# One kernel, attention and two expert layers: 416 slots and a stationary w2 in the second layer, split weights in a ring

## The chip, the cores and the metric

One core of one Trainium2 chip runs the whole program in one launch. The metric is the device time of an execution in microseconds, the median of several. TensorE (PE), VectorE (DVE), ScalarE (ACT), GpSimdE (POOL) and SyncE (SP) run their own instruction streams and meet at semaphores. Times inside the program are from one profiled execution.

## The reference, cut to what matters

```
x  = bucketed attention(q, k, v)          # 2 x 8 heads of 768 x 64, rows become 1536 tokens x 512
# layer one (top 1 of 8 experts), then layer two (top 2 of 8 experts), both:
h = np.maximum(x[mask] @ w1[e], 0.0)      # w1[e]: 512 x 1024
out[mask] += gate[mask, None] * (h @ w2[e])   # w2[e]: 1024 x 512
```

In layer two each of the 1536 tokens goes to two experts. Counted from the reference's inputs, its eight experts get 386, 404, 368, 376, 389, 374, 397 and 378 tokens; those of layer one get 172 to 219.

## The kernel before, in words

Attention takes the first 272 us. Then each layer does a routing (it gives every token a slot in a table of token numbers, `ids`) and goes through its eight experts. An expert has a *macro* of fixed size, 224 slots in layer one and 384 in layer two, and a loop of *rest tiles* of 128 slots (`rest`, run between `r0` and `r1` of `rest_before`) for tokens that the macro has no room for.

A macro on PE (line 1342) is an up-projection and a down-projection. All matmuls are split into a high and a low part (hi x hi, hi x lo, lo x hi). Up has w1 stationary and x moving: 8 blocks of 128 hidden rows, 12 matmuls each, 96 of 384 columns in layer two (two blocks share a bank in layer one). ACT (line 645) writes the high part of relu(h), DVE (line 1011) the low part, both transposed, hidden rows on the partitions. Down has the hidden block stationary and w2 moving: 24 matmuls of 512 columns for every 128 slots, three such tiles in layer two, two in layer one. DVE scales a finished tile by its gates (in layer two it adds what the token has already got, `pv_in`), POOL scatters it to DRAM. During down PE also turns the next expert's x (`x_macro`, four transposes for 128 slots), ACT and DVE split it.

POOL gathers x (`xm`), gates (`gate_m`) and, in layer two, the y of before (`ym`), 128 rows an instruction. SP loads the weights, chunks of 512 KB, eight per expert, into a ring `raw` of four; a chunk's place is free once ACT has copied its high part (line 633) and DVE has taken its low part (line 1000). There are two full sets of split weights, `w_hi[E % 2]` and `w_lo[E % 2]`; in macro e ACT and DVE split all eight chunks of the next expert, one or two ahead of each relu block:

```
act.wait_ge(s["ym_ps"], MT * e)
for i in range(KF // FC):
    split(E + 1, *range(FC * i, FC * (i + 1)))
    a.activation(hT_hi[...], ..., ACT.Relu)
```

The order of each engine is the order in which the code issues; no planner moves anything.

Of the kernel before, what the change touches and what calls it, by code (L numbers as in the profile page):

```python
# [15 lines left out]
def attention_moe_kernel(nc, qT, kT, v, proj, expert_emb, tau, m1_w1, m1_w2,  # L16
# [21 lines left out]
    TWX = MTX * P  # L38
# [10 lines left out]
    RING = NCH // 2  # L49

    ctx = ExitStack()
    with ctx:
# [83 lines left out]
        assert place[0] <= arena_x  # L136
        place[0] = arena_x
        x_sb = sb("x_sb", [P, NT, DM])
        emb, junk_e = sb("emb", [NX, DM])[:], sb("junk_e", [NX, DM])[:]

        place[0] = arena_x
        hT_hi, hT_lo = (sb(f"hT_{n}", [P, KF, TWX], f32r) for n in ("hi", "lo"))
        xTm_hi, xTm_lo = (sb(f"xTm_{n}", [P, KD, TWX], f32r) for n in ("hi", "lo"))
        xm = [sb(f"xm{h}", [P, DM]) for h in range(2)]
        xr = sb("xr", [P, DM])
        ym = [sb(f"ym{h}", [P, DM]) for h in range(2)]
        yr = sb("yr", [P, DM])
        xm.append(xm_last)
        ym.append(ym_last)
        moe_end = place[0]  # L150
        place[0] = arena_x
        hTr_hi, hTr_lo = (sb(f"hTr_{n}", [P, KF, P], f32r) for n in ("hi", "lo"))
        xTr_hi, xTr_lo = (sb(f"xTr_{n}", [P, KD, P], f32r) for n in ("hi", "lo"))
        hid = sb("hid", [P, F])

# [49 lines left out]
        LS = []  # L205
        for L in range(2):
            LS.append({n: sem(f"{n}_l{L}") for n in (
                "idx_m", "xm_in0", "xm_in1", "xm_in2", "xm_ps", "xm_hi", "xm_lo", "up_ps", "up_hi", "up_lo", "ym_ps", "ym_ev",
                "ym_out0", "ym_out1", "ym_out2", "idx_x", "idx_y", "g_in", "gr_in", "pv_in", "pr_in", "xr_in", "xr_ps", "xr_hi", "xr_lo", "h_ps", "h_ev", "hT_ps", "hT_hi",
                "hT_lo", "yr_ps", "yr_ev", "yr_out")})  # L210
# [5 lines left out]
        H0, HT = 0, (2, XTM)  # L216
# [40 lines left out]
        X_AT = ((0, 2), (0, 6), (1, 3))  # L257

        def x_bank(e, h):
            return (XTM, YR, XTR)[h] if e == 0 else XTM  # L260
# [10 lines left out]
        def _(sp):  # L271
# [69 lines left out]
        def _(pool):  # L341
# [49 lines left out]
            def experts(L, x_rows, y_rows):  # L391
# [66 lines left out]
                if L:  # L458
                    landed(NX, r0)
# [986 lines left out]
```

## Time and profile before

| | us |
|---|---|
| median of 3 runs | 869.43 (869.26 to 869.64) |
| profiled execution, device time | 867.25 |
| its span, first to last instruction | 865.5 |
| PE busy | 808.1 (93% of the span) |
| DVE, ACT, POOL busy | 506.9, 418.8, 253.7 |

The span is read in stages: attention to 272, routing of layer one to 293, its experts to 480, routing of layer two to 525, its experts to 858, then the last scatter. A matmul's recorded duration overlaps the next one's, so what a row of matmuls costs is its length in the chain of waits divided by their number, not the duration of one.

### The profile page before, as it was taken

The numbers are of one execution on the slowest core, as the hardware profiler recorded it, in microseconds if no ns is written. First come the engines' busy times: TensorE is split into PE (matmuls) and PEld (weight loads), VectorE is DVE, ScalarE is ACT, GpSimd is POOL, SyncE is SP. The second block draws the span as 40 slices with busy tenths as digits, with TensorE's granted clock in tenths as the row PEclk, the third lists the DMA queues.
The fourth block names the chain that finished last, engine by engine and source line by source line (L and its number), as shares of the span: only waits on it lengthen the run. The fifth ranks groups of instructions, "written<-read, shape, count | busy, mean of one in ns | idle before, by whom it ended". The sixth has DMA issues, their size and how long they took to land.

```text
span 865.5 us, 13123 instructions
## 1 busy us (share of the span) xinstructions
PE 808.1 (93%) x4815; PEld 654.9 (76%) x4815; DVE 506.9 (59%) x861; ACT 418.8 (48%) x684; POOL 253.7 (29%) x256
## 2 busy tenths in 40 slices
PE   7799999999997789999999838999999999999996
PEld 5566566666665779889989738788799897989795
DVE  6688777878868756566666266344265362636221
ACT  6677777777786544445554125143244251525110
POOL 2000000000002523334332306444456474536231
PEclk6899999999999899999999969999999999999999
DMA  6424322030004667676676406435275582545111
GB/s 193 178 74 143 124 77 98 27 149 23 26 2 139 202 201 242 227 236 237 234 240 211 170 7 207 143 97 184 76 243 169 170 275 79 159 146 159 51 38 37
DMA packets 50857, 123.19 MB, mean 142 GB/s; under 512 B 10689, under 2 KB 13505, under 8 KB 50656
## 3 DMA queue, kind: packets, MB, share of 16 engines
q1 hardware_dynamic: 36160, 87.22, 30.4%
q0 software_dynamic: 12032, 28.56, 10.2%
q10 hardware_dynamic: 2592, 6.44, 2.0%
q8 instruction: 45, 0.74, 0.4%
q14 instruction: 28, 0.23, 0.1%
HBM read 109.34 MB, written 17.92 MB: 147 GB/s over the span
## 4 chain that ended last, share of the span: by engine, by line
PE 82%; DVE 8%; DMA 5%; ACT 2%; issue 1%; POOL 0%; SPq 0%; POOLq 0%; DVEq 0%; ACTq 0%
PE ps L1338 27%; PE ps L1356 22%; PE ps L1146 9%; PE ps L1169 8%; PE ps L1155 7%; DMA raw<-in_moe_w 3%; PE ps L1384 3%; PE ps L1310 2%; PE ps L1200 2%; PE ps L1123 1%; DVE w_lo L1000 1%; DVE row_low L782 1%; DMA xm<-x_tokens,ids 1%; ACT w_hi L633 1%; PE ps L1280 1%
## 5 line engine op out<-in xcount | busy, mean ns | idle before, releaser
L633 ACT ACTIVATE w_hi<-raw 128x1024 fp32r<-128x1024 f32 x120 | 125.4, 1056 | 99.0 <-PE ps L1338 75.5
L1000 DVE TENSOR_TENSOR w_lo<-raw,w_hi 128x1024 fp32r<-128x1024 f32 x120 | 145.6, 1225 | 43.0 <-ACT w_hi L633 42.4
L1356 PE MATMUL ps<-xTm_hi,w_hi 128*128 128x224 f32 (+1 forms) x512 | 155.8, 304 | 2.9 <-ACT xTm_hi L621 2.9
L1356 PE MATMUL ps<-xTm_hi,w_lo 128*128 128x224 f32 (+1 forms) x512 | 155.7, 304 | 0.0
L1356 PE MATMUL ps<-xTm_lo,w_hi 128*128 128x224 f32 (+1 forms) x512 | 155.7, 304 | 0.0
L1338 PE MATMUL ps<-w_hi,hT_hi 128*128 128x512 f32 x320 | 129.1, 403 | 1.5 <-DVE hT_lo L1011 1.5
L1338 PE MATMUL ps<-w_hi,hT_lo 128*128 128x512 f32 x320 | 125.5, 392 | 0.0
L1338 PE MATMUL ps<-w_lo,hT_hi 128*128 128x512 f32 x320 | 125.2, 391 | 0.0
L782 DVE TENSOR_REDUCE row_low<-ps 128x1 f32<-128x768 f32 x96 | 91.7, 955 | 44.9 <-PE ps L1146 44.3
L1146 PEld LDWEIGHTS ps<-K,Q 128*128 128x128 f32 (+1 forms) x384 | 68.2, 198 | 59.0 <-issue 35.7
L505 ACT ACTIVATE probs<-ps,exp_in 128x768 f32<-128x768 f32 x96 | 95.1, 991 | 18.6 <-DVE exp_in L786 18.5
L1146 PE MATMUL ps<-K,Q 128*128 128x512 f32 (+3 forms) x384 | 97.4, 377 | 4.6 <-DVE back_w L848 2.9
L1356 PEld LDWEIGHTS ps<-xTm_hi,w_hi 128*128 128x128 f32 x512 | 97.2, 190 | 3.9 <-ACT xTm_hi L621 3.3
L1356 PEld LDWEIGHTS ps<-xTm_lo,w_hi 128*128 128x128 f32 x512 | 97.2, 190 | 0.5
L1356 PEld LDWEIGHTS ps<-xTm_hi,w_lo 128*128 128x128 f32 x512 | 97.2, 190 | 0.0
L1155 PE MATMUL ps<-ident,probs 128*128 128x128 f32 x576 | 82.8, 280 | 1.4 <-ACT probsT L512 0.9
L512 ACT ACTIVATE probsT<-ps 128x512 f32<-128x512 f32 x96 | 57.0, 594 | 51.1 <-PE ps L1155 49.8
L645 ACT ACTIVATE hT_hi<-ps 128x384 fp32r<-128x384 f32 (+1 forms) x96 | 48.6, 507 | 65.5 <-PE ps L1356 65.5
L462 POOL IOTA iota_tile<- 128x1032 f16 x2 | 2.4, 1208 | 258.6 <-PE ps L1146 258.6
L1169 PE MATMUL ps<-probsT,v 128*64 128x384 f32 x360 | 75.9, 515 | 0.0
L1155 PEld LDWEIGHTS ps<-ident,probs 128*128 128x128 f32 x576 | 65.7, 142 | 13.5 <-issue 11.4
L1338 PEld LDWEIGHTS ps<-w_hi,hT_hi 128*128 128x128 f32 x320 | 60.4, 189 | 13.8 <-DVE hT_lo L1011 3.0
(225 smaller groups left out, 1107.9 us busy)
## 6 DMA issues: line engine op xcount, KB each, us to landing
raw<-in_moe_w SPq DMA_DIRECT2D x128, 512.0 KB, 4.8
rows_K<-in_k SPq DMA_DIRECT2D x7, 768.0 KB, 4.5
rows_Q<-in_q SPq DMA_DIRECT2D x7, 768.0 KB, 6.1
v<-in_v SPq DMA_DIRECT2D x8, 384.0 KB, 3.4
out<-xr ACTq DMA_DIRECT2D x1, 3072.0 KB, 16.4
x_sb<-x_tokens SPq DMA_DIRECT2D x12, 256.0 KB, 5.0
x_tokens<-x_sb ACTq DMA_DIRECT2D x1, 1536.0 KB, 5.1
x_tokens<-x_sb ACTq DMA_DIRECT2D x2, 768.0 KB, 4.7
```

The source lines that it names most:

```text
L505: a.activation(probs[s % 2][:], ps[:, sc:sc + 2, :].rearrange("p a n -> p (a n)")[:, 0:S], ACT.Exp, bias=exp_in[:, s % 2, 1:2], scale=exp_ ...
L512: a.activation(probsT[hf][:, 0:NA, head, cq * P:(cq + 1) * P], ps[:, PTA, 0:NA * P].rearrange("p (c n) -> p c n", n=P), ACT.Copy).then_inc ...
L633: a.activation(w_hi[E % 2][:, c, :], raw[:, c % RING, :], ACT.Copy).then_inc(split_hi, 1)
L645: a.activation(hT_hi[:, FC * i:FC * (i + 1), PAD:TW], ps[:, n % UP_BANKS, 0:FC * TW].rearrange("p (k n) -> p k n", n=TW)[:, :, PAD:], ACT. ...
L782: v_.tensor_reduce(lows[:, 1:2], ps[:, sc:sc + 2, :].rearrange("p a n -> p (a n)")[:, 0:S], AX.X, ALU.min)\
L1000: v_.tensor_tensor(w_lo[E % 2][:, c, :], raw[:, c % RING, :], w_hi[E % 2][:, c, :].bitcast(f32), ALU.subtract).then_inc(split_lo, 1)
L1146: last = te.matmul(ps[:, bank, 0:hi - lo], opd[a_][b][0:rows, head, cq * P:(cq + 1) * P], opd[b_][b][0:rows, head, lo:hi], start=(i == 0), ...
L1155: last = te.transpose(ps[:, bank, i * P:(i + 1) * P], probs[s % 2][:, kc * P:(kc + 1) * P], ident[:])
L1169: last = te.matmul(ps[head * D:(head + 1) * D, OB, 0:HALF * P], vv[b][:, head, kc, :], probsT[hf][:, kc, head, :], start=(kc == 0), stop=( ...
L1338: last = te.matmul(ps[:, bank, :], x_[:, fc, cols], w_[par][:, c, w], start=(fc == 0 and i == 0), stop=(fc == KF - 1 and i == 2))
L1356: last = te.matmul(ps[:, n % UP_BANKS, j * TW + PAD:(j + 1) * TW], w_[par][:, kk, f], x_[:, kk, PAD:TW], start=(kk == 0 and m == 0), stop= ...
L1384: last = te.matmul(ps[:, H0 + hf, :], x_[:, kk, :], w_[par][:, kk, w], start=(kk == 0 and i == 0), stop=(kk == KD - 1 and i == 2))
```

## The change

Layer two's macros get 416 slots in four tiles; the first 96 of 512 places are padding, so the first tile holds 32 tokens. Its down-projection is turned round: w2 is stationary and the hidden block moves, four groups (128 output columns each) of 24 matmuls of 416 columns. The result is y transposed; ACT copies each group into `yT`, PE turns it back with four transposes into four banks (`y_back`), and DVE scales the four tiles at the start of the next expert. The rest tiles stay in the code, moved behind the next expert's first up block. Split weights become a ring of twelve chunks (`SLOTS`): an expert's w2 is split in its own up-projection, the next expert's w1 in its down-projection, in both layers. POOL's loop in layer two is written out anew. The load of x for layer two's routing keeps its place behind layer one's output but stands four weight chunks earlier in SP's queue; two more buffers are cleared at the start.

```diff
-    MTS, CAPS = (2, 3), (224, 384)
+    MTS, CAPS = (2, 4), (224, 416)
+    SLOTS = NCH + NCH // 2
...
-        arena_x = arena + 4 * NCH * CW * 4
-        w_hi = [at(f"w_hi{i}", [P, NCH, CW], f32r, arena + 2 * i * NCH * CW * 4) for i in range(2)]
-        w_lo = [at(f"w_lo{i}", [P, NCH, CW], f32r, arena + (2 * i + 1) * NCH * CW * 4) for i in range(2)]
+        wide, part = NCH * CW * 4, SLOTS // 3 * CW * 4
+        hi_at = [arena + (2 * wide + (i - NCH) * CW * 4 if i >= NCH else i * CW * 4) for i in range(SLOTS)]
+        w_hi = [at(f"w_hi{i}", [P, CW], f32r, hi_at[i]) for i in range(SLOTS)]
+        w_lo = [at(f"w_lo{i}", [P, CW], f32r, hi_at[i] + (part if i >= NCH else wide)) for i in range(SLOTS)]
+        arena_x, arena_h = arena + 2 * (wide + part), arena + 4 * wide
...
+        H0, HTS, YRS = 0, ((2, XTM), (XTM, 6)), (YR, 7)
+        UP_TWO, Y_TWO = (2, 5, 6), (0, 1, 3, 7)
...
+        def hi_of(E, c):
+            return w_hi[(NCH * E + c) % SLOTS]
+
+        def lo_of(E, c):
+            return w_lo[(NCH * E + c) % SLOTS]
+        def x_part_of(L, t, bank, h):
+            wide = ps[:, bank, :].rearrange("p (k n) -> p k n", n=P)
+            if L == 0:
+                return t[:, :, h * P:(h + 1) * P], wide
+            pad = PADS[1]
+            return (t[:, :, h * P - pad:(h + 1) * P - pad], wide) if h else (t[:, :, 0:P - pad], wide[:, :, pad:])
...
-                    if E == NX + 1 and c == RING:
+                    if E == NX + 1 and c == 0:
                         load_x2()
...
+                if L:
+                    for e in range(NX + 1):
+                        if 0 < e < NX - 1:
+                            macro_x(e + 1, rest_before(pool, L, e + 1))
+                        if e:
+                            r1 = rest_before(pool, L, e)
+                            if e > 1:
+                                wait(s["xr_in"], 16 * (r0 + e - 1))
+                            rest_x(r0 + e - 1, r0, r0 + MT * e)
+                            for h in range(MT):
+                                wait(s["ym_ev"], MT * (e - 1) + h + 1)
+                                scatter(y_rows, column(e - 1, h), ym[h][:], s[f"ym_out{h}"])
+                            rest_tiles(pool, r0, r1, lambda r: rest(e - 1, r))
+                            r0 = r1
+                        if e < NX:
+                            macro_y_ready(e, r0)
+                    landed(NX, r0)
+                    return
...
-                def split(E, *chunks):
+                    high(s["xr_ps"], k + 2, xTr_hi[:], bank_of(XTR), s["xr_hi"])
+
+                def split(E, c):
                     if E < 2 * NX:
-                        for c in chunks:
-                            act.wait_ge(raw_in[c % RING], raw_count(E, c))
-                            a.activation(w_hi[E % 2][:, c, :], raw[:, c % RING, :], ACT.Copy).then_inc(split_hi, 1)
-
-                def macro(e, r0):
-                    E = e + NX * L
-                    if e:
-                        act.wait_ge(s["ym_ps"], MT * e)
-                        act.wait_ge(s["yr_ps"], r0 + 1)
-                    for i in range(KF // FC):
-                        if E:
-                            split(E + 1, *range(FC * i, FC * (i + 1)))
-                        n = KF // FC * e + i
-                        act.wait_ge(s["up_ps"], n + 1)
-                        a.activation(hT_hi[:, FC * i:FC * (i + 1), PAD:TW],
-                                     ps[:, n % UP_BANKS, 0:FC * TW].rearrange("p (k n) -> p k n", n=TW)[:, :, PAD:],
-                                     ACT.Relu).then_inc(s["up_hi"], 1)
-                        if E == 0:
-                            split(E + 1, *range(FC * i, FC * (i + 1)))
-                    for h in range(MT):
-                        if e + 1 < NX:
-                            x_macro(e + 1, h)
+                        act.wait_ge(raw_in[c % RING], raw_count(E, c))
+                        a.activation(hi_of(E, c)[:], raw[:, c % RING, :], ACT.Copy).then_inc(split_hi, 1)
...
+                def macro(e, r0):
+                    if e:
+                        act.wait_ge(s["ym_ps"], MT * e)
+                        act.wait_ge(s["yr_ps"], r0 + 1)
+                    for i in range(KF // FC):
+                        if e:
+                            split(e, NC1 + i)
+                        n = KF // FC * e + i
+                        act.wait_ge(s["up_ps"], n + 1)
+                        a.activation(hT_hi[:, FC * i:FC * (i + 1), PAD:TW],
+                                     ps[:, n % UP_BANKS, 0:FC * TW].rearrange("p (k n) -> p k n", n=TW)[:, :, PAD:],
+                                     ACT.Relu).then_inc(s["up_hi"], 1)
+                    split(e + 1, 0)
+                    for h in range(MT):
+                        if e + 1 < NX:
+                            x_macro(e + 1, h)
+                        split(e + 1, 1 + h)
+                    split(e + 1, 1 + MT)
...
+                def up_out(e, i):
+                    act.wait_ge(s["up_ps"], KF * e + i + 1)
+                    a.activation(hT_hi[:, i, 0:CAPS[1]], ps[:, UP_TWO[i % 3], 0:CAPS[1]], ACT.Relu).then_inc(s["up_hi"], 1)
+
+                def yT_out(e, j):
+                    if e:
+                        act.wait_ge(s["ym_ps"], MT * e)
+                    act.wait_ge(s["yT_ps"], KD * e + j + 1)
+                    a.activation(yT[:, j, PADS[1]:], ps[:, UP_TWO[(KF + j) % 3], 0:CAPS[1]], ACT.Copy).then_inc(s["yT_ev"], 1)
+
...
+                def macro_two(e, r0):
+                    E = e + NX
+                    up_out(e, 0)
+                    if e:
+                        r0 = rests(e - 1, r0)
+                        act.wait_ge(s["yr_ps"], r0 + 1)
+                    for i in range(1, KF):
+                        if i % 2 and i // 2 < NCH - NC1:
+                            split(E, NC1 + i // 2)
+                        up_out(e, i)
+                    for j in range(KD):
+                        split(E + 1, j)
+                        if e + 1 < NX:
+                            x_macro(e + 1, j)
+                        yT_out(e, j)
+                    return r0
...
-                    macro(e, r0)
-                    r1 = rest_before(act, L, e + 1)
-                    rest_tiles(act, r0, r1, lambda r: rest(e, r))
-                    r0 = r1
+                    if L:
+                        r0 = macro_two(e, r0)
+                    else:
+                        macro(e, r0)
+                        r0 = rests(e, r0)
...
+                def macro_out(e, h, bank):
+                    dve.wait_ge(s["ym_ps"], MT * e + h + 1)
+                    dve.wait_ge(s["g_in"], 16 * MT * (e + 1))
+                    if L:
+                        dve.wait_ge(s["pv_in"], 16 * MT * (e + 1))
+                    elif e:
+                        dve.wait_ge(s[f"ym_out{h}"], 16 * e)
+                    y_out(ym[h][:], bank, gate_m[:, h, e:e + 1], s["ym_ev"])
...
+                    split(e + 1, 0)
...
+                        split(e + 1, 1 + h)
+                    macro_out(e, 0, YM)
+                    split(e + 1, 1 + MT)
+                    macro_out(e, 1, YM + 1)
...
+                def macro_two(e, r0):
+                    E = e + NX
+                    if e:
+                        for h in range(MT):
+                            macro_out(e - 1, h, Y_TWO[h])
+                    up_out(e, 0)
+                    if e:
+                        r0 = rests(e - 1, r0)
+                    for i in range(1, KF):
+                        if i % 2 and i // 2 < NCH - NC1:
+                            split(E, NC1 + i // 2)
+                        up_out(e, i)
+                    for j in range(KD):
+                        split(E + 1, j)
+                        if e + 1 < NX:
+                            x_macro(e + 1, j)
+                    return r0
...
+                    E = e + NX * L
+                    if L:
+                        pe.wait_ge(s["ym_ev"], MT * (e + 1))
...
+                def up_group(e, i):
+                    E = e + NX
+                    if i == 0:
+                        pe.wait_ge(s["xm_hi"], MT * (e + 1))
+                        pe.wait_ge(s["xm_lo"], MT * (e + 1))
+                        weights_ready(E, NC1)
+                    if i >= 3:
+                        pe.wait_ge(s["up_lo"], KF * e + i - 2)
+                    elif e:
+                        pe.wait_ge(s["yT_ev"], KD * (e - 1) + i + 2)
+                    f = slice(i * P, (i + 1) * P)
+                    for kk in range(KD):
+                        for m, (w_of, x_) in enumerate(((hi_of, xTm_hi), (hi_of, xTm_lo), (lo_of, xTm_hi))):
+                            last = te.matmul(ps[:, UP_TWO[i % 3], 0:CAPS[1]], w_of(E, kk)[:, f], x_[:, kk, 0:CAPS[1]],
+                                             start=(kk == 0 and m == 0), stop=(kk == KD - 1 and m == 2))
+                    last.then_inc(s["up_ps"], 1)
...
+                def y_back(e, j):
+                    pe.wait_ge(s["yT_ev"], KD * e + j + 1)
+                    if j == 0 and e:
+                        pe.wait_ge(s["ym_ev"], MT * e)
+                    for h in range(MT):
+                        turned = te.transpose(ps[:, Y_TWO[h], j * P:(j + 1) * P], yT[:, j, h * P:(h + 1) * P], ident[:])
+                        if j == KD - 1:
+                            turned.then_inc(s["ym_ps"], 1)
...
+                def down_group(e, j):
+                    E = e + NX
+                    if j == 0:
+                        weights_ready(E, NCH)
+                    if j < 3:
+                        pe.wait_ge(s["up_lo"], KF * e + 6 + j)
+                    else:
+                        pe.wait_ge(s["yT_ev"], KD * e + 1)
+                    for fc in range(KF):
+                        if j == 0:
+                            pe.wait_ge(s["up_lo"], KF * e + fc + 1)
+                        c, d = NC1 + fc // 2, fc % 2 * DM + j * P
+                        for m, (w_of, h_) in enumerate(((hi_of, hT_hi), (hi_of, hT_lo), (lo_of, hT_hi))):
+                            last = te.matmul(ps[:, UP_TWO[(KF + j) % 3], 0:CAPS[1]], w_of(E, c)[:, d:d + P],
+                                             h_[:, fc, 0:CAPS[1]], start=(fc == 0 and m == 0), stop=(fc == KF - 1 and m == 2))
+                        if fc == 2 and e + 1 < NX:
+                            x_macro(e + 1, j)
+                        if fc == 5 and j:
+                            y_back(e, j - 1)
+                    last.then_inc(s["yT_ps"], 1)
+
+                def macro_two(e, r0):
+                    up_group(e, 0)
+                    if e:
+                        y_back(e - 1, KD - 1)
+                        r0 = rests(e - 1, r0)
+                    for i in range(1, KF):
+                        up_group(e, i)
+                    for j in range(KD):
+                        down_group(e, j)
+                    return r0
...
-                    macro(e)
-                    r1 = rest_before(pe, L, e + 1)
-                    rest_tiles(pe, r0, r1, lambda r: rest(e, r))
-                    r0 = r1
+                    if L:
+                        r0 = macro_two(e, r0)
+                    else:
+                        macro(e)
+                        r0 = rests(e, r0)
+                if L:
+                    y_back(NX - 1, KD - 1)
+                    rests(NX - 1, r0)
```

Three places in the engines' own order. On ACT in layer two, the end of one expert's up-projection (`w_hi` is a split of a weight chunk, `hT_hi` the high part of a relu block, `xTm_hi` of the next x), before:

```order
L633 ACTIVATE w_hi_113<-raw 128x1024
L645 ACTIVATE hT_hi<-ps 128x384
L633 ACTIVATE w_hi_113<-raw 128x1024
L645 ACTIVATE hT_hi<-ps 128x384
L633 ACTIVATE w_hi_113<-raw 128x1024
L645 ACTIVATE hT_hi<-ps 128x384
L621 ACTIVATE xTm_hi<-ps 128x4x128 x3
```

and now, to the first group of down:

```order
L674 ACTIVATE w_hi_118<-raw 128x1024
L706 ACTIVATE hT_hi<-ps 128x416 x2
L674 ACTIVATE w_hi_119<-raw 128x1024
L706 ACTIVATE hT_hi<-ps 128x416
L674 ACTIVATE w_hi_120<-raw 128x1024
L660 ACTIVATE xTm_hi<-ps 128x4x32
L712 ACTIVATE yT<-ps 128x416
```

The last chunk of the expert's own w2 (`w_hi_119`) stands behind the seventh relu block and ahead of the eighth; before, the chunk there was the next expert's. On DVE in layer two, the turn from one expert to the next (`ym` a finished tile of y, `hT_lo` the low part of a relu block), before:

```order
L979 TENSOR_TENSOR xTm_lo<-ps,xTm_hi 128x4x128 x2
L991 SCALAR_TENSOR_TENSOR ym_149<-ps,gate_m,ym_149 128x512
L979 TENSOR_TENSOR xTm_lo<-ps,xTm_hi 128x4x128
L991 SCALAR_TENSOR_TENSOR ym_150<-ps,gate_m,ym_150 128x512
L991 SCALAR_TENSOR_TENSOR ym_65<-ps,gate_m,ym_65 128x512
```

and now:

```order
L1056 TENSOR_TENSOR xTm_lo<-ps,xTm_hi 128x4x128
L1070 SCALAR_TENSOR_TENSOR ym_174<-ps,gate_m,ym_174 128x512
L1070 SCALAR_TENSOR_TENSOR ym_175<-ps,gate_m,ym_175 128x512
L1070 SCALAR_TENSOR_TENSOR ym_65<-ps,gate_m,ym_65 128x512
L1070 SCALAR_TENSOR_TENSOR ym_176<-ps,gate_m,ym_176 128x512
L1112 SCALAR_TENSOR_TENSOR hT_lo<-ps,hT_hi 128x416
L284 TENSOR_LOAD sched
```

All four tiles of y stand in one row, ahead of the next expert's first relu block. On ACT in layer one, one expert, before:

```order
L633 ACTIVATE w_hi_112<-raw 128x1024 x2
L645 ACTIVATE hT_hi<-ps 128x2x224
L633 ACTIVATE w_hi_112<-raw 128x1024 x2
L645 ACTIVATE hT_hi<-ps 128x2x224
```

and now:

```order
L674 ACTIVATE w_hi_118<-raw 128x1024
L694 ACTIVATE hT_hi<-ps 128x2x224
L674 ACTIVATE w_hi_119<-raw 128x1024
L694 ACTIVATE hT_hi<-ps 128x2x224
L674 ACTIVATE w_hi_120<-raw 128x1024
L660 ACTIVATE xTm_hi<-ps 128x4x128
L674 ACTIVATE w_hi_121<-raw 128x1024
L660 ACTIVATE xTm_hi<-ps 128x4x128
L674 ACTIVATE w_hi_122<-raw 128x1024
L674 ACTIVATE w_hi_123<-raw 128x1024
```

Half of the splits have moved from up to down, and the last chunk of w2 stands between the last two relu blocks.

## Rows read from the trace of the kernel before

**Rows 1.** Busy time by stage; length, then each engine (instructions), clock, DMA share.

```profile
core 0: us, PE busy (x) PEld busy (x) DVE busy (x) ACT busy (x) POOL busy (x), PEclk, DMA share, GB/s
293.09:320.65 27.56, 24.16 (x152) 21.61 (x153) 17.27 (x18) 11.28 (x14) 11.59 (x11) 0.94 0.72 242
320.65:480.20 159.55, 158.09 (x1057) 142.45 (x1056) 99.03 (x110) 76.99 (x96) 58.06 (x58) 1.00 0.66 225
525.28:858.44 333.16, 326.97 (x1668) 289.76 (x1668) 142.54 (x180) 109.03 (x161) 160.66 (x139) 1.00 0.44 142
858.44:865.50 7.06, 0.00 (x0) 0.00 (x0) 0.75 (x1) 0.00 (x0) 0.98 (x1) 0.73 0.09 35
```

**Rows 2.** Chain of waits in layer two: start us, us, what.

```profile
658.42 16.66 PE ps L1356 x96
675.09 2.08 PE ps L1338 x9
677.16 0.44 PE ps L1310 x4
677.60 2.78 PE ps L1338 x12
...
692.85 16.66 PE ps L1356 x96
...
741.89 16.66 PE ps L1356 x96
...
842.08 16.38 PE ps L1338 x72
```

**Rows 3.** Chain of waits in layer one, first and second expert.

```profile
304.40 5.23 DMA raw<-in_moe_w
...
320.81 10.71 PE ps L1356 x96
```

**Rows 4.** Timeline of PE in layer one: [idle before <-releaser].

```profile
312.71 1.09 PE L1310 MATMUL ps<-ident,xm 128*128 128x128 f32 x4 [3.40 <-DVE xTm_lo L979]
...
359.62 0.50 PE L1338 MATMUL ps<-w_hi,hT_hi 128*128 128x512 f32 x1 [0.95 <-DVE hT_lo L1011]
359.95 0.40 PE L1338 MATMUL ps<-w_lo,hT_hi 128*128 128x512 f32 x1
```

**Rows 5.** Timeline of ACT and DVE in an expert's first up block.

```profile
660.56 0.49 ACT L645 ACTIVATE hT_hi<-ps 128x384 fp32r<-128x384 f32 x1 [0.91 <-PE ps L1356]
660.95 1.05 ACT L633 ACTIVATE w_hi<-raw 128x1024 fp32r<-128x1024 f32 x1
...
659.68 1.23 DVE L1000 TENSOR_TENSOR w_lo<-raw,w_hi 128x1024 fp32r<-128x1024 f32 x1 [0.47 <-ACT w_hi L633]
661.09 0.56 DVE L1011 SCALAR_TENSOR_TENSOR hT_lo<-ps,hT_hi 128x384 fp32r<-128x384 f32 x1 [0.18 <-ACT hT_hi L645]
662.03 1.23 DVE L1000 TENSOR_TENSOR w_lo<-raw,w_hi 128x1024 fp32r<-128x1024 f32 x1 [0.39 <-ACT w_hi L633]
```

**Rows 6.** Groups by form: busy, mean ns | idle before.

```profile
L645 ACT ACTIVATE hT_hi<-ps 128x448 fp32r<-128x448 f32 x32 | 17.1, 535 | 9.1 <-PE ps L1356 9.1
```

**Rows 7.** Start of layer two: POOL's third gather, DVE's slot table.

```profile
519.58 1.00 POOL L382 DMA_INDIRECT xm<-x_tokens,ids  x1 [0.30 <-issue]
...
511.14 0.70 DVE L957 TENSOR_TENSOR oh_hi<-iota_tile,r_hi 128x1032 f16<-128x1032 f16 x1
```

**Rows 8.** The end: last DVE and POOL instructions.

```profile
858.48 0.75 DVE L991 SCALAR_TENSOR_TENSOR ym<-ps,gate_m,ym 128x512 f32<-128x512 f32 x1 [4.69 <-PE ps L1338]
...
860.02 0.98 POOL L387 DMA_INDIRECT out<-ym,idx_m  x1 [4.40 <-DVE ym L991]
```

**Rows 9.** Groups of POOL's gathers in one expert of layer two.

```profile
L382 POOL DMA_INDIRECT gate_m<-gates,idx_m x3 | 5.6, 1859 | 0.9 <-issue 0.9
L382 POOL DMA_INDIRECT ym<-out,idx_m x3 | 5.3, 1772 | 0.9 <-issue 0.9
```

**Rows 10.** Timeline of PE in attention: six transposes into two banks.

```profile
200.01 0.82 PE L1155 MATMUL ps<-ident,probs 128*128 128x128 f32 x6
200.76 0.87 PE L1169 MATMUL ps<-probsT,v 128*64 128x384 f32 x4
```

More of the change, by code:

```diff
@@ L351, in _ @@
             g.memset(ones_bf[:], 1.0)
-            for rows in (*xm[0:2], xr, *ym[0:2], yr):
+            for rows in (*xm[0:2], xm[3], xr, *ym[0:2], ym[3], yr):
                 g.memset(rows[:], 0.0)
@@ L457, in experts @@
                     r0 = r1
-                if L:
-                    landed(NX, r0)
             def slot_iotas():
@@ L617, in experts, with high, bank_of @@
                 TW, FC, PAD = MT * P, 4 // MT, PADS[L]
-                def high(ps_sem, count, dst, bank, done):
+                HT = HTS[L]
+                def high(ps_sem, count, dst, src, done):
                     act.wait_ge(ps_sem, count)
-                    a.activation(dst, ps[:, bank, :].rearrange("p (k n) -> p k n", n=P), ACT.Copy).then_inc(done, 1)
+                    a.activation(dst, src, ACT.Copy).then_inc(done, 1)
+                def bank_of(bank):
+                    return ps[:, bank, :].rearrange("p (k n) -> p k n", n=P)
@@ L1050, in experts @@
                 for e in range(NX):
-                    macro(e)
-                    r1 = rest_before(dve, L, e + 1)
-                    rest_tiles(dve, r0, r1, lambda r: rest(e, r))
-                    r0 = r1
+                    if L:
[4 more added lines that the diff above has]
+                if L:
+                    for h in range(MT):
+                        macro_out(NX - 1, h, Y_TWO[h])
+                    rests(NX - 1, r0)
             weigh(PAIRS - 1, 0)
@@ L1333, in weights_ready, with down @@
                     pe.wait_ge(split_lo, NCH * E + n)
-                def down(par, bank, hi, lo, cols, fc):
+                def down(E, bank, hi, lo, cols, fc):
                     c, w = NC1 + fc // 2, slice(fc % 2 * DM, (fc % 2 + 1) * DM)
-                    for i, (x_, w_) in enumerate(((hi, w_hi), (hi, w_lo), (lo, w_hi))):
-                        last = te.matmul(ps[:, bank, :], x_[:, fc, cols], w_[par][:, c, w],
+                    for i, (x_, w_of) in enumerate(((hi, hi_of), (hi, lo_of), (lo, hi_of))):
+                        last = te.matmul(ps[:, bank, :], x_[:, fc, cols], w_of(E, c)[:, w],
                                          start=(fc == 0 and i == 0), stop=(fc == KF - 1 and i == 2))
@@ L1368, in macro @@
                                 pe.wait_ge(s["up_lo"], KF // FC * e + fc // FC + 1)
-                            last = down(par, YM + g % 2, hT_hi, hT_lo, slice(h * P, (h + 1) * P), fc)
+                            last = down(E, YM + g % 2, hT_hi, hT_lo, slice(h * P, (h + 1) * P), fc)
                             if (h, fc) in X_AT[0:MT] and e + 1 < NX:
@@ L1382, in up @@
                         for kk in ks:
-                            for i, (x_, w_) in enumerate(((xTr_hi, w_hi), (xTr_hi, w_lo), (xTr_lo, w_hi))):
-                                last = te.matmul(ps[:, H0 + hf, :], x_[:, kk, :], w_[par][:, kk, w],
+                            for i, (x_, w_of) in enumerate(((xTr_hi, hi_of), (xTr_hi, lo_of), (xTr_lo, hi_of))):
+                                last = te.matmul(ps[:, H0 + hf, :], x_[:, kk, :], w_of(E, kk)[:, w],
                                                  start=(kk == 0 and i == 0), stop=(kk == KD - 1 and i == 2))
```

147 lines of the change are left out of this document (80 added, 67 removed).

## The prediction

> **What bounds the kernel now.** I read the stages first. In layer two's experts PE is busy 327.0 of 333.2 us at a granted clock of 1.00 (2.4 GHz), DVE 142.5, ACT 109.0, POOL 160.7; in layer one's experts after the first, PE 158.1 of 159.6 [rows 1]. The chain of waits says the same: one expert of layer two is nothing but PE, 96 matmuls of up, then down with four transposes of x three times in between [rows 2]. So time changes by what PE issues, and by waits put into its stream. From one up-projection to the next an expert without a rest tile takes 692.85 - 658.42 = 34.43 us, one with a rest tile 741.89 - 692.85 = 49.04 [rows 2]. A rest tile costs 14.6.
>
> Costs per matmul, from the chain: 384 columns 16.66/96 = 0.1735 us, 512 columns 16.38/72 = 0.2275 [rows 2], 224 columns 10.71/96 = 0.1116 [rows 3]. Four transposes in between cost 0.44 [rows 2].
>
> Layer one is bound by PE with a flaw: its first expert takes 27.56 us [rows 1] where 10.71 + 48 x 0.2275 + 2 x 0.44 = 22.5 would do. PE stood 3.40 us for DVE's part of the next x, which was queued behind splits whose chunks had not landed (a load of 5.23 us is on the chain) [rows 3, 4].
>
> **The change part by part.**
>
> *Rest tiles.* The token counts (at most 404) all fit 416. Four exceed 384 (386, 404, 389, 397), and the trace has four rest tiles. All go.
>
> *Bigger macros.* No row has 416 columns. Between 384 and 512 the line gives 0.1735 + 0.054 x 32/128 = 0.1870; carried on from 224 and 384 it gives 0.1859. The nearest forms themselves, 0.1735 and 0.2275, bound it; the three measured forms lie on one line within 0.002, so I take 0.1870 and let 1.7 us (1536 x 0.0011) go into the range. Up and down have 96 each: 192 x 0.187 = 35.9. Transposes: four blocks for x (three before) and four for `yT`, each 0.44 as the x blocks: 3.5. That `yT` goes to four banks where x goes to one is a rival below.
>
> The Trainium skill ("TensorE: Matmul & The Clock Gate", section "Back-to-back issue gap") gives an isolated gap of N/2.4 + 2.5 ns, which is 162.5 ns at 384 columns; the chain shows 173.5. By the rule 416 columns would take 175.8 ns and the sum would be 17 us lower, an estimate; the measured line decides.
>
> *A new wait at the end of up.* Down's first matmul now needs the expert's own w2. On ACT its last chunk stands behind the seventh relu block. From that block's end: 0.03 to start, relu of 416 columns about 0.51 (between 0.49 and 0.535) less the 0.10 by which the next instruction starts early, split 1.05, 0.03, DVE's subtraction 1.23, 0.03 to PE: 2.78 [rows 5, 6]. Meanwhile PE has one block, 12 x 0.187 - 0.16 (a matmul's recorded end of 0.33 against its 0.17 step) = 2.08. PE waits 0.70, and the restart costs 0.10 (359.62 to 359.95 is 0.33 instead of 0.23) [rows 4]: 0.8 per expert, 6.4 in all. Queued behind it are only down's matmuls. The ends: nothing, were the split ahead of the relu; 1.4, should one more DVE pass of 0.56 come in between [rows 5].
>
> *Sum for layer two's experts.* Seven of 35.9 + 3.5 + 0.8 = 40.2 and a last one of 35.9 + 1.3 + 0.8 + 0.2 = 38.2 make 319.7 against 333.2: -13.5. So each expert without a rest tile gets 5.8 dearer.
>
> *Layer one, ring of twelve.* The splits that held DVE in the first expert go to down, where the loads have had the whole up phase; the 3.40 wait and its slow restart go: -5.05. The other seven hold 159.6 - (7 x 22.5 - 0.9) = 2.9 of waits, of which one of 0.95 is DVE being late with hT_lo [rows 4]; loads are now asked for evenly, and I take half, -1.4. Late next is the same w2 wait as in layer two: 0.03 + 0.43 + 1.05 + 0.03 + 1.23 + 0.03 = 2.80 against 24 x 0.1116 - 0.16 = 2.52, so 0.28 + 0.10 = 0.38, seven times: +2.7. Net -3.75; the ends are 0 and -6.5.
>
> *Start of layer two.* A fourth gather stands in POOL's row: 1.00 + 0.30 = 1.3 later. The slot table has 51 columns for 43: two DVE passes of 0.70 grow by 0.13 each [rows 7]. Together +1.6.
>
> *The end.* Before, the last tile went out alone: DVE 0.75, POOL's scatter, landing, 7.06 in all [rows 1, 8]. Now four tiles come out at once, after ACT's copy (0.54) and PE's transposes (0.44 + 0.16 + 0.03). DVE's 0.75 each hide behind POOL, whose three more scatters take 0.98 + 0.3 each: 3.9. +5.1; the ends are +1.2 (the scatters overlap in landing) and +7.
>
> *At nothing.* POOL's two more clears at the start lie before PE's first score; the earlier place of the x load waits for the same output of layer one, and the weight chunks behind it are wanted only from layer two's first up; the branch over the rest tiles at an expert's turn is on every engine before as well, and there up follows down without a gap (658.42 follows at once) [rows 2]; DVE's own branch lies inside the 0.47 it waits for ACT [rows 5], which is also the most it could cost PE per expert (+3.3).
>
> *Sum.* -13.5 - 3.75 + 1.6 + 5.1 = -10.55. The profiled execution took 867.25, so 856.7 for it; the median of the runs is 2.2 above it, 869.43, so I predict **858.9**.
>
> **The rivals.**
>
> *The w2 wait doesn't show.* If ACT and DVE had the last chunk done in time, 6.4 + 2.7 would go: 849.8. For it: both are idle half the stage [rows 1]. Against: on both engines the chunk's split is in line behind the relu block, and their rows show each starting only after the one before.
>
> *Layer one gives nothing back.* The loads stay late and the waits of 5.05 and 1.4 remain somewhere else: 865.4. For it: DMA is 0.72 busy in the first expert [rows 1]. Against: by the start of down the first four chunks had been split in the trace of before, and later ones get a whole phase.
>
> *DVE's row of four tiles holds the next expert* (slower). The four y tiles stand ahead of the first relu block on DVE, and they need `pv_in`, POOL's gather of the old y. Undelayed, they are done 2.24 + 0.60 + 0.03 + 4 x 0.75 = 5.9 after the expert's start, the relu's low part at 6.5; PE's fourth block needs it at 3 x 2.24 + 0.44 = 7.2. Margin 0.7. Every us beyond costs seven times, and the change is slower than before from a wait of 10.55/7 = 1.5 us, tiles 2.2 late. With 3 us of wait: 879.9. For it: POOL's gathers of gates and y take 1.86 and 1.77 plus 0.3 each [rows 9], four of each now. Against: an expert's POOL work comes to 8 x 2.1 for these, 8 x 1.35 for x and scatters and some 4 for index copies and xr, 32 of 40.2 us, and it is in order from before the expert's start, so the y gather ends about 12 us before it is wanted.
>
> *Transposes into four banks don't overlap.* If each cost its recorded duration of about 0.27 instead of 0.11, a block costs 1.09, 32 blocks +20.8: 879.7; slower from 0.77 a block. In attention six transposes over two banks take 0.75 [rows 10], 0.125 each with restart, which speaks against it. The Trainium skill (same page, section "Part 4: PE-mode transpose") counts about 275 ns for one in a kernel; the rows show that as a duration and not as a step.
>
> *The change doesn't do what it says:* a rest tile would still run if a count passed 416. None does; under one in a hundred.
>
> **How the numbers follow.** Forecast as worked out (855 to 863) 0.64; no w2 wait 0.10; layer one gives nothing 0.13; DVE's row 0.07; transposes 0.04; the page's matmul gap (about 842) 0.02. The range takes in the first rival below, the second and half the upper ends above: 849.5 to 868. It leaves out DVE's row, transposes, the page's gap and a little of both tails. This kernel's runs differ by 0.04%; a difference under 0.2% (867.7 to 871.2) I call none. Faster: 0.64 + 0.10 + 0.02 + 0.09 of the second rival = 0.85. Same: 0.04, the rest of that rival. Slower: 0.11.
>
> **What the profile after would show.** Right: 192 matmuls of 416 columns per expert at a step of 0.187; no `xr` transposes on PE; PE idle about 0.6 us before the first down matmul in all eight experts of layer two, by DVE's w_lo, and 0.2 in seven of layer one; layer two's expert stage 320 us, its experts 40.2 apart; layer one's first expert near 22.5; 12 us from the last matmul to the end. Wrong: a step other than 0.186 to 0.188; PE waiting before its fourth up block for hT_lo, or behind `y_back`; PE waiting for w_lo at the start of up; a first expert still above 25.

## The result, and the profile after

The changed kernel takes 865.05 us (median of 20 runs, 860.91 to 867.97) against 869.35 for the kernel before (20 runs, 866.32 to 873.15): a ratio of 0.9947, 95% interval 0.9931 to 0.9963. The forecast was 858.9, a ratio of 0.988. The direction was right, the size came to under half.

The profiled execution after took 867.61 us with a span of 865.9, one of the slowest of its runs. The same kernel profiled once more (run e8) took 863.47. Stages in us, from the first up-projection of a layer to the last matmul of its experts:

| | before | after | after, again |
|---|---|---|---|
| to layer one's first up | 293.1 | 296.4 | 293.6 |
| layer one's experts | 187.1 | 184.0 | 184.0 |
| to layer two's first up | 45.1 | 47.1 | 48.4 |
| layer two's experts | 333.2 | 325.9 | 323.1 |
| the end | 7.1 | 12.5 | 12.6 |
| span | 865.5 | 865.9 | 861.7 |

The first row varies between executions: layer one's first up starts at 291.7 to 296.4 in the profiles of changed kernels (294.2 on average) and at 293.1 in both of the kernel before, so that a us there may belong to the change without being shown. The third row varies in part with the loading of x, which takes 3.69 us of the chain in the first profile and 4.43 in the second. What the change certainly owns stands in the other rows. They answer to [rows 1], here of the first profile after:

```profile
296.37:319.15 22.78, 22.78 (x152) 20.59 (x153) 12.65 (x14) 7.17 (x10) 8.35 (x9) 1.00 0.54 170
319.15:480.41 161.26, 159.80 (x1057) 143.32 (x1056) 103.54 (x110) 76.42 (x96) 62.01 (x59) 1.00 0.72 226
...
527.46:853.37 325.91, 321.13 (x1772) 312.29 (x1772) 144.91 (x180) 121.53 (x183) 155.88 (x143) 0.99 0.48 146
853.37:865.90 12.53, 0.66 (x5) 0.42 (x4) 2.73 (x4) 0.52 (x1) 3.99 (x4) 0.68 0.16 64
```

Layer one's first expert is down from 27.56 to 22.78. Layer two's experts are only 7.25 shorter, with PE idle 4.8 in them, and its clock in that stretch is 0.99. The chain of waits of one expert of layer two, which answers to [rows 2]:

```profile
651.91 2.29 PE ps L1537 x12
654.20 0.44 PE ps L1546 x4
654.63 15.88 PE ps L1537 x84
670.52 0.60 issue
671.12 1.93 PE ps L1563 x9
673.05 0.44 PE ps L1423 x4
673.49 4.55 PE ps L1563 x24
678.04 0.44 PE ps L1423 x4
...
692.57 2.27 PE ps L1537 x12
```

One expert takes 692.57 - 651.91 = 40.66; all six between the first and the last take 40.6 to 40.7. A matmul of 416 columns costs 15.88/84 = 0.1890, a block of transposes 0.44, also the one into four banks (L1546). The 0.60 at the turn to down has no releaser ("issue"). The rows of ACT and DVE at such a turn say more:

```profile
629.93 0.52 ACT L706 ACTIVATE hT_hi<-ps 128x416 fp32r<-128x416 f32 x1 [0.80 <-PE ps L1537]
...
628.08 1.05 ACT L674 ACTIVATE w_hi<-raw 128x1024 fp32r<-128x1024 f32 x1
...
629.16 1.22 DVE L1078 TENSOR_TENSOR w_lo<-raw,w_hi 128x1024 fp32r<-128x1024 f32 x1 [0.36 <-ACT w_hi L674]
...
630.49 0.43 PE L1563 MATMUL ps<-hT_hi,w_hi 128*128 128x416 f32 x1 [0.59 <-issue]
```

DVE's last split of w2 ends at 629.16 + 1.22 = 630.38, and PE's first down matmul starts at 630.49, the last up matmul having ended at 629.89.

And the start of layer two, first the windows before it and the chain's first up, then the same up in the profile taken again:

```profile
525.46:527.46 2.00, 0.54 (x5) 0.33 (x5) 1.23 (x2) 0.60 (x1) 0.52 (x2) 0.81 0.00 0
527.46:529.46 2.00, 2.00 (x6) 1.92 (x7) 0.00 (x0) 0.00 (x0) 1.69 (x2) 0.50 0.15 37
...
533.46:535.46 2.00, 2.00 (x12) 1.96 (x12) 1.22 (x1) 0.41 (x1) 1.79 (x1) 0.98 0.24 83
...
527.46 21.16 PE ps L1537 x96
```

```profile
524.00:526.00 2.00, 0.55 (x4) 0.33 (x5) 1.38 (x2) 0.60 (x1) 0.51 (x2) 1.00 0.00 0
526.00:528.00 2.00, 2.00 (x11) 1.98 (x12) 0.00 (x0) 0.00 (x0) 1.70 (x2) 1.00 0.15 41
...
526.00 18.39 PE ps L1537 x96
```

At 96 x 0.189 = 18.1 the first profile lost 3.0 us here. Its granted clock was at 0.50 (1.2 GHz) when up began, having fallen in the 2 us before (0.81 on average), in which PE was busy 0.54 us; it came back six us into up. In the second profile PE was busy just as little ahead of up, 0.55 of 2 us, and the clock stayed at 1.00. What it took beyond 18.1, some 0.25, isn't the clock: the kernel before takes as much over, 16.88 in place of 16.66 (its row stands at e11), at a clock of 1.00 and with PE busy 0.54 of 2 us ahead of up:

```profile
523.28:525.28 2.00, 0.54 (x4) 0.33 (x5) 1.38 (x2) 1.42 (x2) 0.51 (x2) 1.00 0.00 0
525.28:527.28 2.00, 2.00 (x12) 2.00 (x13) 1.23 (x1) 0.12 (x1) 1.70 (x2) 1.00 0.26 51
```

### The profile page after: what moved, and what is told of

The parts are those of the page before. It is cut to its first block, busy times and chain, and to the rows that moved or that the text cites. A ratio compares the mean times of both kernels' runs of the same rounds, so it can differ in the third digit from the quotient of the medians.

```text
span 865.9 us, 13306 instructions
## 1 busy us (share of the span) xinstructions
PE 806.1 (93%) x4927; PEld 678.2 (78%) x4927; DVE 512.7 (59%) x861; ACT 426.8 (49%) x704; POOL 255.3 (29%) x267
## 4 chain that ended last, share of the span: by engine, by line
PE 87%; DVE 6%; DMA 3%; issue 2%; POOL 1%; ACT 1%; SPq 0%; DVEq 0%; POOLq 0%; ACTq 0%
PE ps L1537 17%; PE ps L1563 17%; PE ps L1451 10%; PE ps L1469 10%; PE ps L1258 9%; PE ps L1281 8%; PE ps L1267 7%; PE ps L1423 2%; PE ps L1546 2%; PE ps L1235 2%; PE ps L1312 2%; DVE row_low L858 1%; DMA xm<-x_tokens,ids 1%; PE ps L1392 1%; DMA tau_sb<-in_moe_tau 1%
## 5 line engine op out<-in xcount | busy, mean ns | idle before, releaser
L858 DVE TENSOR_REDUCE row_low<-ps 128x1 f32<-128x768 f32 x96 | 91.7, 955 | 45.1 <-PE ps L1258 44.4
L1563 PE MATMUL ps<-hT_hi,w_hi 128*128 128x416 f32 x256 | 95.0, 371 | 4.8 <-issue 4.8
L1537 PE MATMUL ps<-xTm_hi,w_hi 128*128 128x416 f32 x256 | 91.7, 358 | 1.5 <-ACT xTm_hi L660 1.5
L1537 PE MATMUL ps<-xTm_hi,w_lo 128*128 128x416 f32 x256 | 91.3, 357 | 0.0
L1537 PE MATMUL ps<-xTm_lo,w_hi 128*128 128x416 f32 x256 | 90.6, 354 | 0.0
L1563 PE MATMUL ps<-hT_hi,w_lo 128*128 128x416 f32 x256 | 89.7, 350 | 0.0
L1563 PE MATMUL ps<-hT_lo,w_hi 128*128 128x416 f32 x256 | 89.7, 350 | 0.0
L706 ACT ACTIVATE hT_hi<-ps 128x416 fp32r<-128x416 f32 x64 | 33.2, 518 | 85.6 <-PE ps L1537 85.6
L1469 PE MATMUL ps<-xTm_hi,w_hi 128*128 128x224 f32 x256 | 70.2, 274 | 1.5 <-ACT xTm_hi L660 1.5
L1469 PE MATMUL ps<-xTm_hi,w_lo 128*128 128x224 f32 x256 | 70.2, 274 | 0.0
L1469 PE MATMUL ps<-xTm_lo,w_hi 128*128 128x224 f32 x256 | 70.0, 273 | 0.0
## 6 DMA issues: line engine op xcount, KB each, us to landing
out<-xr ACTq DMA_DIRECT2D x1, 3072.0 KB, 15.6
```

What stands on the lines that cost most here:

```text
L858: v_.tensor_reduce(lows[:, 1:2], ps[:, sc:sc + 2, :].rearrange("p a n -> p (a n)")[:, 0:S], AX.X, ALU.min)\
L1469: last = te.matmul(ps[:, n % UP_BANKS, j * TW + PAD:(j + 1) * TW], w_of(E, kk)[:, f], x_[:, kk, PAD:TW], start=(kk == 0 and m == 0), stop= ...
L1537: last = te.matmul(ps[:, UP_TWO[i % 3], 0:CAPS[1]], w_of(E, kk)[:, f], x_[:, kk, 0:CAPS[1]], start=(kk == 0 and m == 0), stop=(kk == KD - ...
L1563: last = te.matmul(ps[:, UP_TWO[(KF + j) % 3], 0:CAPS[1]], w_of(E, c)[:, d:d + P], h_[:, fc, 0:CAPS[1]], start=(fc == 0 and m == 0), stop= ...
```

## The experiments

**e1: PE waits for w2 by the chunk.** Down's first group waits for each chunk ahead of the matmuls that read it, in both layers:

```diff
-                    if j == 0:
-                        weights_ready(E, NCH)
...
                         if j == 0:
+                            if fc % 2 == 0:
+                                weights_ready(E, NC1 + fc // 2 + 1)
                             pe.wait_ge(s["up_lo"], KF * e + fc + 1)
```

> The changed kernel, but PE waits for each chunk of w2 by itself, ahead of the matmuls that read it, and no longer for all of them at the first matmul of down (both layers). Theory (down starts late because the expert's last w2 chunk is split late): PE's idle time at the turn from up to down, 0.60 us in all eight experts of layer two and 0.21 in seven of layer one, goes, and with it the 0.10 of a restart: 8 x 0.70 + 7 x 0.31 = 7.8 us less than the changed kernel, about 857. The last chunk is read 18 matmuls later, 3.4 us, so it makes no new wait. Rival (the idle time is PE's own turn, since the trace names no releaser for it but issue): 0.60 and 0.21 stay, 865.

854.24 (853.44 to 855.72), ratio 0.9819 (0.9804 to 0.9834), 11 us less than the changed kernel. Up runs into down without a gap:

```profile
580.64 0.35 PE L1537 MATMUL ps<-xTm_hi,w_lo 128*128 128x416 f32 x1
580.83 0.35 PE L1563 MATMUL ps<-hT_hi,w_hi 128*128 128x416 f32 x1
```

```profile
562.38 2.29 PE ps L1537 x12
...
565.11 15.88 PE ps L1537 x84
580.99 1.70 PE ps L1563 x9
...
602.17 2.29 PE ps L1537 x12
```

An expert of layer two takes 602.17 - 562.38 = 39.79 in its chain, 0.84 to 0.87 less, one of layer one 22.74 for 23.16. That is 8 x 0.85 + 7 x 0.42 = 9.7. So "issue" in the chain was the w2 wait, and the rival falls. The runs with fewer slots below bear it out: the shorter PE's last up block, the longer this "issue", 0.60 at 416 columns, 0.65 at 404, 0.66 at 400 and 0.75 at 384. The wait cost more than the idle time shown, because the end of a matmul is recorded 0.16 after the next could have started and the restart is 0.08 slow: 0.60 + 0.16 + 0.08 = 0.84. The rest of the 11, about 1, isn't assigned; executions of one kernel differ by more. In this profile no matmul of layer two's first up ran at half clock (18.39 for the 96), but layer one's took 12.58 us for 10.95 at a clock of 0.56 to 0.58.

**e2: the two added clears later.** POOL clears the fourth tiles after attention:

```diff
-            for rows in (*xm[0:2], xm[3], xr, *ym[0:2], ym[3], yr):
+            for rows in (*xm[0:2], xr, *ym[0:2], yr):
                 g.memset(rows[:], 0.0)
...
+            for rows in (xm[3], ym[3]):
+                g.memset(rows[:], 0.0)
```

> The changed kernel, but POOL clears the two buffers that were added (the fourth tiles of x and y) after attention and not in its first 6 us. Theory (the two clears on POOL hold DVE's first instructions, which took 3.37 us for four and 1.61 for the cast of K where the kernel before shows 2.59 and 0.85): both durations go back, the first row minimum stands at about 13.5 us and not at 14.85, and the start gets 1.4 us shorter, up to 3 if PE's clock, which is low from 31.8 to 36, comes earlier as well: 862 to 863.7. Rival (the start differs by the loads of that one execution): the row minimum stays near 14.9, 865.

863.84, ratio 0.9927 (0.9911 to 0.9943): 1.2 us under the changed kernel, with intervals that overlap. DVE's first instructions, in this run and then in the changed kernel's second profile:

```profile
2.88 1.21 DVE L813 TENSOR_SCALAR proj_two<-proj_raw 64x6 f32<-64x6 f32 x4 [0.99 <-DMA proj_raw<-in_proj]
4.87 0.56 DVE L824 CAST K<-rows_K 128x768 fp32r<-128x768 f32 x1 [0.79 <-DMA rows_K<-in_k]
14.31 0.96 DVE L860 TENSOR_REDUCE row_low<-ps 128x1 f32<-128x768 f32 x1
```

```profile
2.86 3.54 DVE L811 TENSOR_SCALAR proj_two<-proj_raw 64x6 f32<-64x6 f32 x4 [0.97 <-DMA proj_raw<-in_proj]
4.80 1.99 DVE L822 CAST K<-rows_K 128x768 fp32r<-128x768 f32 x1
13.84 0.96 DVE L858 TENSOR_REDUCE row_low<-ps 128x1 f32<-128x768 f32 x1
```

DVE's first instructions are shorter without the clears, but they are as short with them in some executions (0.80 and 0.88 in e1), and the row minimum doesn't follow: it comes at 14.31 without the clears and at 13.10 to 14.86 with them. So the clears aren't shown to cost anything. They aren't acquitted either: seven of the eleven profiles with them have the minimum at 14.83 to 14.86, the kernel before at 13.48 and 13.33.

**e3: idle transposes ahead of layer two.**

```diff
                 for h in range(MT):
                     x_macro(0, h)
+                    if L:
+                        keep_clock((4, 4, 4, 10)[h])
```

> The changed kernel, with 4, 4, 4 and 10 idle transposes on PE behind the four x transposes ahead of layer two's first expert. Theory (PE's clock falls to half before the first up because the fourth gather makes a longer stretch of little PE work): the first 17 matmuls take 0.189 us and not 0.347, 2.7 us less, 862.4; the first expert takes 40.3 and not 43.0. Rival (the clock falls there whatever PE does): the half clock stays and so does the time, 865. Should the idle transposes come in the way of the x transposes, the first up starts up to 0.5 later.

864.66, ratio 0.9935 (0.9913 to 0.9958): no change that can be told from the changed kernel. The first up took 19.57, 1.4 lost. One gather landed late in this run (5.23 us for 3.58), PE was busy 0.12 of the two us before the last transposes, and the clock fell again. So this run doesn't test the theory; e7 and e9 repeat it with denser work.

**e4: 404 slots**, `CAPS = (224, 404)`.

> The changed kernel with 404 slots in place of 416 (the largest count is 404, so still no rest tile). Theory (a matmul costs its columns at 2.4 GHz and a fixed 15.7 ns, as 416 columns at 0.1890 us show): 404/2.4 + 15.7 = 184.0 ns, 1536 x 0.0050 = 7.7 us less, 857.4. Rival (columns are paid in pieces of 32): 0.189 stays, 865. Second rival (the forecast's line through 384 and 512 columns holds and only 416 stands off it): 0.1735 + 0.054 x 20/128 = 0.1819, 10.9 us less, 854.

856.35, ratio 0.9836 (0.982 to 0.9852). The chain has

```profile
609.00 15.39 PE ps L1537 x84
```

0.1832 a matmul: 404/2.4 + 14.9 ns. So columns aren't paid in pieces of 32, and the first rival falls. The step lies between the theory's 0.1840 and the second rival's 0.1819, nearer to the theory. 1536 x 0.0058 = 8.9 us, and the time fell by 8.7.

**e5: 384 slots, the rest as changed** (`MTS, CAPS = (2, 3), (224, 384)`, loops over three tiles).

> The changed kernel with 384 slots in three tiles as before, so w2 stationary, the ring and the late rest tiles stay and the four rest tiles come back. Theory (the slots pay, turning down round costs): an expert without a rest tile takes 192 x 0.1735 + 3 x 0.44 + 4 x 0.33 + 0.84 = 36.8 us against 34.43 before, with one 14.6 more; layer two's experts 8 x 36.8 - 1.3 + 58.4 = 351 against 333.2, and with layer one's -3 and the end's +4 the time is 888. The step of a matmul is 0.1735 in up and in down, if the fixed 15.7 ns belong to 416 columns; if they belong to the new code (ring, turned down), it is 384/2.4 + 15.7 = 0.1757, 3.4 us more, 891. Rival (turning round pays by itself): under 869.

907.43, ratio 1.0435 (1.0397 to 1.0472). An expert without a rest tile takes 710.89 - 673.88 = 37.01 (36.8 expected), 2.6 more than before, and 384 columns still cost 14.57/84 = 0.1735:

```profile
673.88 2.09 PE ps L1537 x12
675.97 0.33 PE ps L1546 x3
676.29 14.57 PE ps L1537 x84
690.87 0.75 issue
```

Most of the 19 us above the 888 expected are the four rest tiles: in its new place the second takes 618.18 to 673.88 less 37.0, so 18.7, where one took 14.6. PE stands 2.1 us there for DVE's three y tiles, and the clock falls: over the tile's first 4 us it is 0.58, and its first 18 matmuls take 5.96 us where they took 4.37. So turning round costs, the slots pay, and the late rest tile is dearer.

**e6: 400 slots**, one execution.

> The changed kernel with 400 slots; one count (404) is larger, so one rest tile runs. Asked of it is the step of a 400-column matmul: 400/2.4 + 15.8 = 0.1825 us if every number of columns that isn't a multiple of 128 pays about 16 ns beside its columns (404 and 416 do); 0.1800 if the 13.4 of 384 columns hold for multiples of 16. Its time by the first: 856.4 - 1536 x 0.0017 + 14.6 = 868.

880.93. A 400-column matmul costs 0.1823, the first number:

```profile
669.08 15.31 PE ps L1537 x84
```

The time is 13 above the sum. The rest tile took 21.5 us in place of 14.6: PE stood 4.47 for the gather of its x, and the tile's first 18 matmuls took 6.08, at half clock, for 4.37. The other 6 are in part the clock in the first up (2.9 lost); the rest is open.

**e7: waits by the chunk, 404 slots, idle transposes 8, 8, 8, 14.**

> The changed kernel with waits for w2 by the chunk, 404 slots, and 8, 8, 8 and 14 idle transposes behind the x transposes ahead of layer two. Theory (the edits touch different terms and add up): 854.2 with the waits alone, 7.2 less for 1536 matmuls at 0.1843 in place of 0.1890, and 1.5 less where the clock holds into the first up: 845.5. Rival (with shorter blocks ACT and DVE come late in up, a relu pair and a split being 2 x 0.55 + 1.05 us of ACT in 4.4): a wait of 0.3 or more before the up blocks, 849 or more. On the clock, theory: with PE busy nearly without a gap from the first row of idle transposes to up, all 96 first matmuls take 0.184; rival: some of them take twice as long (0.34) as in the run with 4, 4, 4 and 10.

847.5 (845.32 to 849.08), ratio 0.9742 (0.9715 to 0.977). That is within 2 us of the expected 845.5: the terms add up. The first up took

```profile
526.26 17.79 PE ps L1537 x96
```

which is 96 x 0.185: none at half clock, and no wait in the up blocks.

**e8: the changed kernel once more.**

> The changed kernel itself, profiled once more. Theory (the late start of the profiled execution and the half clock in layer two's first expert are matters of one execution, the first up beginning about where the clock falls again): DVE's first row minimum comes between 13.1 and 14.3 us in place of 14.85, and the first 96 matmuls of layer two lose some other amount than 2.9 us, between 0 and 3; everything between, as 40.6 us per expert, is the same within 0.1. Rival (both belong to the kernel): 14.85 and 2.9 again.

863.47. The row minimum at 13.84, the first up at 18.39 without a matmul at half clock, 40.66 per expert: as the theory has it for this execution. For the row minimum it doesn't last: six other profiles (e5 to e7, e9, e10, e12) stand at 14.83 to 14.86, as the first did.

**e9: waits by the chunk and the denser idle transposes, 416 slots.**

> The changed kernel with waits for w2 by the chunk and 8, 8, 8 and 14 idle transposes behind the x transposes ahead of layer two, 416 slots. Theory (with PE busy nearly without a gap the clock holds into up): all 96 first matmuls at 0.189, 18.2 us for them; the profile before, where 4, 4, 4 and 10 left PE idle for 1.9 us, lost 1.3. Rival (it held by chance once): up to 3 us are lost.

854.64. The first up and the windows ahead of it:

```profile
522.00:524.00 2.00, 2.00 (x19) 1.86 (x18) 1.28 (x2) 0.60 (x1) 0.52 (x2) 1.00 0.00 0
524.00:526.00 2.00, 2.00 (x12) 1.99 (x12) 0.00 (x0) 0.00 (x0) 1.70 (x2) 1.00 0.12 33
...
524.07 18.30 PE ps L1537 x96
```

None ran at half clock. The time can't show what that is worth: e1 without the idle transposes took 854.24, and lost nothing in layer two's first up either.

**e10: e7 with the last group of down in two halves** (columns 0 to 148, copied and turned back while columns 148 to 404 are computed, in a second bank).

> The kernel with waits by the chunk, 404 slots and idle transposes, and the very last group of down done in two halves, the slots of the first two tiles (148) and then those of the last two (256), so that two tiles go out while the second half is computed. Theory (the end is POOL's row of four scatters, 1.3 us each): two of the four, 2.6 us, go out beside PE; the halves cost 24 x (148/2.4 + 256/2.4 + 18 + 15) ns = 4.9 us where one pass took 4.4; the end from the last matmul to the last instruction drops from 12.5 to about 9.5, the time by 2, from 847.5 to 845.5. Rival (the end is the landing of the last scatter and what follows it): 12 us stay, 848.

845.51 (843.89 to 847.1), ratio 0.9713 (0.9691 to 0.9735), 2.0 less than e7, as expected. POOL's four scatters at the end of it:

```profile
832.38 1.02 POOL L408 DMA_INDIRECT out<-ym,idx_m  x1 [13.91 <-DVE ym L1073]
833.70 1.00 POOL L408 DMA_INDIRECT out<-ym,idx_m  x1 [0.30 <-issue]
835.01 0.98 POOL L408 DMA_INDIRECT out<-ym,idx_m  x1 [0.30 <-DVE ym L1073]
836.29 0.98 POOL L408 DMA_INDIRECT out<-ym,idx_m  x1 [0.30 <-issue]
```

The first starts where PE ends (832.62), not 2.6 after it as in the changed kernel, and the end takes 9.7 for 12.5. This is the best version run: 2.9% under the kernel before, 2.3% under the changed one.

**e11: the kernel before once more**, for the clock.

> The kernel before itself, profiled once more. Theory (with three gathers the first up of layer two begins soon enough after the clock's rise, the fourth gather brings the loss): all 96 first matmuls of layer two take 0.1735, 16.9 us for them, as in the first profile. Rival (the kernel before loses the clock there as often): a part of them takes twice as long, 18 us or more. The start of attention varies in it too: DVE's first row minimum somewhere between 13 and 15 us.

870.59. The first up took the same 16.88 for the 96, no loss of clock, as in its first profile; the row minimum came at 13.33.

```profile
528.58 16.88 PE ps L1356 x96
```

**e12: 320 slots**, one execution (939.81, a rest tile in each expert).

> The changed kernel with 320 slots in three tiles, so that every expert runs a rest tile; only the step of a 320-column matmul is asked of it. 256, 384 and 512 columns cost 10.9, 13.5 and 13.4 ns beside their columns, 400, 404 and 416 cost 15.6 to 16.6. If only whole multiples of 128 are cheap: 133.3 + 16 = 0.1493 us; if multiples of 64 are: 0.1468 or less.

```profile
577.74 12.31 PE ps L1537 x84
```

12.31/84 = 0.1465: 13.2 ns beside the columns, the second number.

## Why the prediction was wrong

The mechanism held: the rest tiles went, and the time fell. The step that failed is the sum for layer two's experts, "-13.5", by the size of one of its terms, the step of a 416-column matmul, and by one that it lacked, the granted clock in the first up. Measured: -10.0 where the clock held (e8), -7.25 where it didn't. The time lies inside the range of 849.5 to 868, but above the band of 855 to 863 for the sum as worked out. It lies next to the second rival's 865.4, whose mechanism didn't come about. That the range held is luck.

- "I take 0.1870" for a 416-column matmul: 0.1890. 1536 x 0.0020 = 3.1 us, the largest miss. The 1.7 put into the range for it was too little, and the prediction's own sign of being wrong, "a step other than 0.186 to 0.188", came. The line was the fault: 320, 384 and 512 columns cost 13.2 to 14.2 ns beside their columns, 400, 404 and 416 cost 14.9 to 15.7. And the 224-column point doesn't belong on a line: e10's 148-column matmuls step at the same 0.111. The Trainium skill ("TensorE: Matmul & The Clock Gate", "Back-to-back issue gap") gives an isolated gap of N/2.4 + 2.5 ns; no step in these runs is near it, 416 columns stand at 189.0 for 175.8.
- The clock in layer two's first up, which the forecast did not think of. Beyond 96 times their own step, the profiles without dense PE work ahead of it took 3.0 us more (after), 1.6 (e2), 1.4 (e3), 1.8 (e4), 1.7 (e5), 2.9 (e6), and 0.25 (e1, e8, e12), which is no loss of clock. With dense work three profiles out of three lost nothing (e7, e9, e10), and the kernel before lost nothing in two. e5 has three gathers like the kernel before and still lost, so the fourth gather is not shown to be the cause. PE's work in the 2 us ahead of up was the same in the first profile after, in e8 and in the kernel before (0.54 to 0.55 us), so that doesn't decide it alone; the cause stays open. Dense PE work there held the clock three times out of three, which speaks for it as a remedy, where three of nine held without it. The Trainium skill (same page, "Part 1: The HAM clock gate") says that one kernel can show different numbers of slow matmuls from run to run. The first profile, with 17 of them, and e8, with none, agree.
- The start of layer two, "together +1.6": 2.0 in the first profile and 3.3 in the second, in part the loading of x.
- The w2 wait was right in place and price: 0.84 for 0.8 in layer two, 0.42 for 0.38 in layer one. That it showed as "issue" and not as DVE's w_lo was not foreseen. The rival without it falls, and e1 shows what it cost.
- The count of transposed blocks was right in sum and wrong in place: the last expert also turns back y of the one before, 0.44, and the first expert has none to turn back.
- Layer one: -3.1 for -3.75. The first expert gave 4.8 of 5.05, the others lost 1.7 and not 1.3. "Layer one gives nothing back" falls.
- The end: +5.5 for +5.1, and e10 shows that POOL's row of scatters makes it.
- DVE's row of four y tiles held nobody, transposes into four banks cost 0.44 a block like the others, no rest tile ran: these rivals fall.
- Two more clears "at nothing": not distinguishable from nothing in the time (e2), with up to a us at the start of the program open.

Together 3.1 for the step, about 1.5 for the clock (the mean of the nine profiles without dense work), 0.7 for layer one, 0.4 each for the start and the end, 0.3 for the wait: 6.4. The median missed the forecast by 6.2. The small terms are less than executions differ by, so only the first two are sure.

## What to carry to other kernels

Sum a change over its matmuls only with a step measured at that very number of columns: two nanoseconds by 1536 was more than a quarter of the forecast gain. When an operand is produced in the same phase that ends in its use, wait for it by the piece and not for all of it at the door: here that was worth more than twice the whole change. A wait may be booked as "issue"; look at what the other engines finish just before it ends, and take the wait away to see that it goes.

## What the runs showed of the hardware

- What a matmul costs beside its columns depends on how many they are: 13.2 ns at 320 and 13.5 at 384, but 15.6 at 400, 14.9 at 404 and 15.7 at 416. Multiples of 64 come out cheap in the three measured (320, 384, 512); why is open. At 148 and at 224 columns the step is the same, 0.111.
- The clock at the start of a phase is not a property of the kernel alone: the same code lost 3.0 us in layer two's first up in one execution and none in another, with PE equally busy in the 2 us ahead of it.
- DVE's cast of K took 0.56 to 1.99 us in the first 7 us, from one execution to the next. POOL was clearing buffers beside it in the short ones too, so the cause is not shown.
